# Attention of a three-stage kernel: head outputs formed transposed, with values and state as stationary operands in two column halves of TensorE

## The chip, the cores and the metric

The kernel runs on one core of one Trainium2 chip. The metric is the device time of one execution in microseconds, lower is better; the figure of a version is the median of its runs. Before the change it is 1055.29 us, the median of three runs (1050.0 to 1062.11).

## The reference

Three stages follow each other; only the first one matters here. It is a decaying linear attention with B = 4 batches, H = 8 heads, S = 768 steps and head size D = 48 (the decay is a complex number per step and channel, cut to a magnitude below 1):

```python
for t in range(S):
    ar, ai = (a_re_n[:, :, t, :, None], a_im_n[:, :, t, :, None])
    new_re = ar * S_re - ai * S_im
    new_im = ar * S_im + ai * S_re
    kv = np.einsum('bhd,bhe->bhde', k[:, :, t], v[:, :, t])
    S_re, S_im = (new_re + kv, new_im)
    y[:, :, t] = np.einsum('bhd,bhde->bhe', q[:, :, t], S_re)
```

Its output, 3072 tokens of 384 numbers, goes through a mixture of eight experts with a router, and then through a feed-forward layer of width 2048. All of it is float32.

## The kernel before, in words

The program runs five blocks one after the other, with all engines leaving one block before the next begins: `attention`, `step_by_step` (a check whether the fast form is allowed; its loop doesn't run for these inputs), `routing`, `experts`, `feed_forward`. Only `attention` changes in what it does.

In `attention` a first part turns the decays into logarithms and angles. Then come 24 chunks of 128 steps, n = 6 i + c for batch i and chunk c = 0 to 5 of that batch; the first 18 are a loop of three turns over a body of six chunks, the last six are written out. Every engine has its own `step(i, c, last)`, and semaphores tie them together. For a chunk n:

- TensorE (`pe`, L487 to L520) forms the scores of the eight heads (L492, into psA), the state's increment from k and v (L499, into psKV; not for c = 5), the sums of logarithms for chunk n + 2 (L472), and turns the rotated q and k of chunk n + 1 so that they lie transposed (`turn`, L474 to L485: four units u of four heads each, q and k in turn, into the three banks of psT). Then it forms the head outputs y in psY: for each head one product with the masked scores (L513) and, for c > 0, one with the state (L516) that adds to it. The fourth turning unit stands in the middle of y (L518). The stationary operand is the masked scores (128 columns) or the turned q (128 columns), the moving one v or state with 48 columns.
- ScalarE (`act`) forms two decay factors for chunk n + 2 (`decays`, L306 and L307), copies the four turned units of chunk n + 1 out of psT (`evacuate`, L315), and then copies y of chunk n to `x_sb` (L336).
- VectorE (`dve`) masks the scores (L409), updates the state (L421, L423), and rotates q of chunk n + 2 (L387, L392). GpSimd (`pool`) rotates k of chunk n + 2. SyncE (`sp`) loads q, k and v and, after every batch, stores its six chunks of `x_sb` (L239).

A product of float32 operands stands in the trace as two records on TensorE (PE) and two weight loads (PEld); a transposition as one of each. psY is a single bank: y of the next chunk waits (`y_ok`) until y of this one is copied.

```python
mm = pe.matmul(psY[:, h * D:(h + 1) * D], att[:, h], v_t[c % 2][:, h * D:(h + 1) * D],
               start=True, stop=(c == 0))
if c:
    mm = pe.matmul(psY[:, h * D:(h + 1) * D], qkT[c % 2][:, 0, h], state[c % 2][:, h],
                   start=False, stop=True)
if more and h == H // 2 - 1:
    turn(n + 1, (c + 1) % NC, (3,))
```

Of the kernel before, what the change touches and what calls it, by code (L numbers as in the profile page):

```python
# [18 lines left out]
NC = S // P  # L19
MID = P // 2  # L20
DM = H * D
BC = NC * DM
# [16 lines left out]
def attention(nc, ctx, qk, v, a_re, a_im, x_sb, x_all, x_saved, seen, ident, ones, causal):  # L39
# [18 lines left out]
    qk_t = [sb(f"qk{i}", [P, 2, DM]) for i in range(2)]  # L58
    v_t = [sb(f"v{i}", [P, DM]) for i in range(2)]
    decay = [sb(f"decay{i}", [P, 2, DM]) for i in range(2)]  # L60
# [3 lines left out]
    att = sb("att", [P, H, P])  # L64
    state = [sb(f"state{i}", [2 * D, H, D]) for i in range(2)]
    gT = sb("gT", [2 * D, B, H, GR])
# [27 lines left out]
    q_rotated = sem("q_rotated"); k_rotated = sem("k_rotated"); qk_tr = sem("qk_tr"); qk_ok = sem("qk_ok")  # L94
    score = sem("score"); masked = sem("masked"); y_sum = sem("y_sum"); y_ok = sem("y_ok")
    kv_sum = sem("kv_sum"); kv_read = sem("kv_read"); state_ok = sem("state_ok")
# [4 lines left out]
    def batch(b):  # L101
        return slice(b * NC, (b + 1) * NC)

    def across(t):
# [9 lines left out]
    with nc.Block() as block:  # L114
        @block.gpsimd
        def _(pool):
# [6 lines left out]
            pool.memset(causal[:], 1.0).then_inc(cdone, 1)  # L123
            pool.memset(half_pi[:], math.pi / 2).then_inc(cdone, 1)
            pool.wait_ge(cdone, 8)
            pool.affine_select(out=ident[:], in_=ident[:], compare_op=ALU.not_equal, fill=1.0, base=0,
# [57 lines left out]
            def step(i, c, last):  # L184
# [14 lines left out]
            with pool.Fori(0, B - 1) as i:  # L199
                for c in range(NC):  # L200
                    step(i, c, False)
            for c in range(NC):
                step(B - 1, c, True)

        @block.sync
        def _(sp):
            for b in range(B):
                for t, src, arrived in ((cos, a_re, re_in[b]), (sin, a_im, im_in[b])):
                    sp.dma_start(t[:, batch(b)], src[:, b].rearrange("p (c n) -> p c n", c=NC)).then_inc(arrived, 16)

            def load_qk(n, par):
                sp.dma_start(qk_t[par][:], qk[:, bass.ds(n, 1)].rearrange("p o r n -> p (o r) n")).then_inc(qk_in[par], 16)

            def load_v(n, par):
                sp.dma_start(v_t[par][:], flat(v[:, bass.ds(n, 1)])).then_inc(v_in[par], 16)
            for n in range(2):
                load_qk(n, n)
                load_v(n, n)
            for n in range(2):
                sp.wait_ge(q_rotated, n + 1)  # L220
                sp.wait_ge(k_rotated, n + 1)
                load_qk(n + 2, n)

            def step(i, c, last):
# [11 lines left out]
                if c == NC - 1:  # L236
                    sp.wait_ge(y_ok, n + 2)
                    sp.sem_inc(ticks["sp"])
                    sp.dma_start(tokens(x_all)[:, bass.ds(i * NC, NC)], x_sb[:, bass.ds(i * NC, NC)]).then_inc(x_saved, 16)  # L239
            with sp.Fori(0, B - 1) as i:  # L240
                for c in range(NC):
                    step(i, c, False)
            for c in range(NC):
                step(B - 1, c, True)

        @block.scalar
        def _(act):
# [49 lines left out]
            act.preload_act_table_set(LOG_EXP)  # L297
            act.sem_inc(y_ok)

            def decays(n, par, first):  # L300
# [6 lines left out]
                act.activation(decay[par][:, 1], psL[:, 0:DM], ACT.Exp, scale=-1.0).then_inc(e_ok, 1)  # L307

            def evacuate(n, c, par, first=False):

                if not first:
                    act.wait_ge(y_sum, n)
                for u in range(4):
                    act.wait_ge(qk_tr, n * 4 + u + 1)
                    act.activation(qkT[par][:, u % 2, 4 * (u // 2):4 * (u // 2) + 4, :],  # L315
                                   psT[(c * 4 + u) % 3][0:2 * D].rearrange("p (h t) -> p h t", h=4), ACT.Copy)\
                       .then_inc(qk_ok, 1)
# [11 lines left out]
            def step(i, c, last):  # L329
# [3 lines left out]
                if not (last and c + 1 >= NC):  # L333
                    evacuate(n + 1, (c + 1) % NC, (c + 1) % 2)
                act.wait_ge(y_sum, n + 2)
                act.activation(flat(x_sb[:, bass.ds(n, 1), 0:DM]), psY[:, 0:DM], ACT.Copy).then_inc(y_ok, 1)  # L336
            with act.Fori(0, B - 1) as i:
                for c in range(NC):
                    step(i, c, False)
            for c in range(NC):  # L340
                step(B - 1, c, True)

        @block.vector
        def _(dve):
# [52 lines left out]
            for n in range(2):  # L397
                dve.wait_ge(qk_in[n], 16)
                rotate_q(n, n, True)
            dve.wait_ge(g_tr, 1)  # L400
            dve.tensor_copy(gT[:].rearrange("p b h g -> p (b h g)"), psKV[0:2 * D, 0:B * H * GR]).then_inc(kv_read, 1)

            def attend(i, c):
# [8 lines left out]
                if c < CK:  # L412
                    m = i * CK + c + 1
                    g = gT[:, bass.ds(i, 1), :, c + 1:c + 2].rearrange("p o h g -> p (o h) g").broadcast_to([2 * D, H, D])
                    kv = psKV[0:2 * D, 0:DM].rearrange("p (h e) -> p h e", h=H)
                    new = state[(c + 1) % 2]
                    dve.wait_ge(kv_sum, m)
                    if c == 0:
                        dve.tensor_copy(new[:], kv).then_inc(kv_read, 1)
                    else:  # L420
                        dve.tensor_tensor(new[:], state[c % 2][:], kv, ALU.add).then_inc(kv_read, 1)  # L421
                    dve.wait_ge(kv_read, m + 1)
                    dve.tensor_tensor(new[:], new[:], g, ALU.mult).then_inc(state_ok, 1)  # L423
# [7 lines left out]
            with dve.Fori(0, B - 1) as i:  # L431
                for c in range(NC):
                    step(i, c, False)
            for c in range(NC):
                step(B - 1, c, True)

        @block.tensor
        def _(pe):
# [35 lines left out]
            def turn(n, c, units, first=False):  # L474
# [4 lines left out]
                for u in units:  # L479
                    if not (first and u < 3):  # L480
                        pe.wait_ge(qk_ok, n * 4 + u - 2)
                    for h in range(4):
                        src = (qrot, krot)[u % 2][c % 2][:, 4 * (u // 2) + h].rearrange("p r d -> p (r d)")
                        mm = pe.transpose(psT[(c * 4 + u) % 3][0:2 * D, h * P:(h + 1) * P], src, ident[:])
                    mm.then_inc(qk_tr, 1)  # L485

            def step(i, c, last):  # L487
# [8 lines left out]
                if c < CK:  # L496
                    pe.wait_ge(kv_read, i * CK + c + 1)
                    for h in range(H):
                        mm = pe.matmul(psKV[0:2 * D, h * D:(h + 1) * D], krot[c % 2][:, h].rearrange("p r d -> p (r d)"),  # L499
                                       v_t[c % 2][:, h * D:(h + 1) * D], start=True, stop=True)  # L500
                    mm.then_inc(kv_sum, 1)
# [30 lines left out]
            mm.then_inc(g_tr, 1)  # L532
            with pe.Fori(0, B - 1) as i:
                for c in range(NC):
                    step(i, c, False)
            for c in range(NC):
                step(B - 1, c, True)

# [16 lines left out]
def step_by_step(nc, ctx, qk, v, a_re, a_im, x_sb, x_all, x_saved, seen, y_steps, ones):  # L555
# [31 lines left out]
    with nc.Block() as block:  # L587
# [26 lines left out]
        def _(sp):  # L614
            sp.wait_ge(bad_ok, 1)
            with sp.If(outside(sp) > 0):
                sp.sem_inc(yrow_free)
                with sp.Fori(0, NC) as c:
                    with sp.Fori(0, P) as p:
# [4 lines left out]
                        for b in range(B):  # L624
# [9 lines left out]
                            sp.dma_start(vrow[:, b * H:(b + 1) * H].rearrange("p h e -> p (h e)"),  # L634
                                         v[bass.ds(p, 1), bass.ds(tile, 1)].rearrange("o t n -> (o t) n")
                                         .broadcast_to([D, DM])).then_inc(loaded, 16)
                        sp.wait_ge(y_row, n + 2)
# [834 lines left out]
```

## Time and profile before

| | |
|---|---|
| median of three runs | 1055.29 us (1050.0 to 1062.11) |
| span of the profiled execution, first to last instruction | 1055.7 us |
| TensorE busy (PE) | 901.6 us, 85% |
| weight loads (PEld) | 766.9 us, 73% |
| the 24 chunks of attention | about 127 to 334 us of the span |

The profile is of one execution. The span is what the page gives of its time; it lies 0.4 us above the median of the runs shown. "Idle before" is the time for which an engine did nothing ahead of an instruction, and the name behind the arrow is what ended that idle time. In a timeline, consecutive instructions of one line are merged into one row with their count; a row's start minus the next row's start of the same engine gives the pitch, since the durations of matmuls overlap.

### The profile page before, as it was taken

To read this page: it belongs to the slowest core of one execution; us is meant where nothing else is said; L and a number is where in the kernel's file an instruction comes from. 1 tells how busy PE (TensorE), PEld (TensorE's weight loads), DVE (VectorE), ACT (ScalarE), POOL (GpSimd) and SP (SyncE) were. 2 spreads that over 40 slices of the span, in tenths; PEclk is the share of its full clock that TensorE was granted. 3 is DMA by queue.
4 is the path that set the end of the run, shared out by engine and by line. 5 is a ranking of instruction groups with operands and counts; after the bars stand their busy time and mean duration, and the time that the engine had idled before them with its cause. 6 is when DMAs were issued, how large, how long until landed. Compare 5 with 4: busy or idle time off the path is not lost. (4 is left out here: it accounts for less than half of the span.)

```text
span 1055.7 us, 14915 instructions
## 1 busy us (share of the span) xinstructions
PE 901.6 (85%) x5358; PEld 766.9 (73%) x5359; DVE 534.7 (51%) x636; ACT 402.0 (38%) x504; POOL 313.2 (30%) x236
## 2 busy tenths in 40 slices
PE   0169699999997835999999489999989989989988
PEld 0015499999997315878787377978968969869778
DVE  6958455656563562111111058268087185383581
ACT  6687633334442610101111046165164262452460
POOL 8760244444442412122222113024032032040140
PEclk9999699999998966999999899999999999999999
DMA  9000112323222441254453100010100100100000
GB/s 383 20 0 0 31 49 72 127 74 106 92 73 81 211 193 61 101 198 164 153 188 121 60 30 1 23 38 0 60 0 15 45 0 15 45 0 22 8 1 30
DMA packets 22767, 76.27 MB, mean 72 GB/s; under 512 B 2418, under 2 KB 14708, under 8 KB 19412
## 3 DMA queue, kind: packets, MB, share of 16 engines
q1 hardware_dynamic: 20564, 69.23, 18.1%
q0 software_dynamic: 2176, 6.69, 2.0%
q8 instruction: 16, 0.26, 0.1%
q14 instruction: 11, 0.09, 0.0%
HBM read 63.32 MB, written 12.59 MB: 72 GB/s over the span
## 5 line engine op out<-in xcount | busy, mean ns | idle before, releaser
L1245 POOL TENSOR_TENSOR g_lo<-tb,g_hi 128x1024 fp32r<-128x1024 f32 x42 | 104.6, 2490 | 329.9 <-ACT g_hi L1276 316.8
L1355 PE MATMUL ps_ffn<-x_hi,w_ffn_hi 128*128 128x512 f32 x288 | 116.5, 404 | 27.5 <-DVE tb L1325 26.4
L1355 PE MATMUL ps_ffn<-w_ffn_hi,g_hi 128*128 128x384 f32 x384 | 129.3, 337 | 0.0
L1357 PE MATMUL ps_ffn<-w_ffn_hi,g_lo 128*128 128x384 f32 x384 | 128.4, 334 | 0.0
L1356 PE MATMUL ps_ffn<-w_ffn_lo,g_hi 128*128 128x384 f32 x384 | 128.3, 334 | 0.0
L1315 DVE TENSOR_SCALAR tb<-tb 128x1024 f32<-128x1024 f32 x48 | 39.8, 829 | 162.9 <-ACT tb L1264 162.9
L1357 PE MATMUL ps_ffn<-x_hi,w_ffn_lo 128*128 128x512 f32 x288 | 114.9, 399 | 0.0
L1356 PE MATMUL ps_ffn<-x_lo,w_ffn_hi 128*128 128x512 f32 x288 | 114.6, 398 | 0.0
L1175 PEld LDWEIGHTS ps_moe<-xT,w_expert 128*128 128x128 f32 x768 | 90.8, 197 | 6.5 <-issue 2.5
L1175 PE MATMUL ps_moe<-xT,w_expert 128*128 128x128 f32 x768 | 91.0, 280 | 2.1 <-issue 2.1
L1125 ACT ACTIVATE hid<-ps_moe 128x512 f32<-128x512 f32 x32 | 19.1, 597 | 185.9 <-PE ps_moe L1175 155.7
L1318 DVE SCALAR_TENSOR_TENSOR tb<-tb 128x1024 f32<-128x1024 f32 x48 | 87.7, 1827 | 1.6
L1355 PEld LDWEIGHTS ps_ffn<-x_hi,w_ffn_hi 128*128 128x128 f32 x288 | 55.6, 193 | 44.4 <-DVE tb L1325 31.4
L1185 PE MATMUL ps_moe<-w_expert,hid 128*128 128x384 f32 x256 | 85.2, 486 | 0.0
L1268 ACT ACTIVATE tb<-tb 128x1024 f32<-128x1024 f32 x48 | 50.9, 1061 | 86.5 <-DVE tb L1318 84.2
L170 POOL TENSOR_TENSOR qk<-qk,decay 128x384 f32<-128x384 f32 x24 | 30.7, 1281 | 152.3 <-ACT decay L307 152.3
L1355 PEld LDWEIGHTS ps_ffn<-w_ffn_hi,g_hi 128*128 128x128 f32 x384 | 72.1, 188 | 0.3 <-DVE g_lo L1332 0.3
L1356 PEld LDWEIGHTS ps_ffn<-w_ffn_lo,g_hi 128*128 128x128 f32 x384 | 72.1, 188 | 0.0
L1357 PEld LDWEIGHTS ps_ffn<-w_ffn_hi,g_lo 128*128 128x128 f32 x384 | 72.1, 188 | 0.0
L444 PE MATMUL ps_att<-logr,halves 128*7 128x384 f32 x48 | 20.2, 581 | 59.5 <-POOL logr L162 59.5
L1185 PEld LDWEIGHTS ps_moe<-w_expert,hid 128*128 128x128 f32 x256 | 47.4, 190 | 29.7
L513 PE MATMUL ps_att<-v,att 128*128 128x48 f32 x384 | 67.3, 267 | 0.1
(188 smaller groups left out, 1685.2 us busy)
## 6 DMA issues: line engine op xcount, KB each, us to landing
w_expert<-w_in SPq DMA_DIRECT2D x16, 1536.0 KB, 9.8
qk<-qk_in SPq DMA_DIRECT2D x24, 384.0 KB, 3.2
cos<-a_re_in SPq DMA_DIRECT2D x4, 1152.0 KB, 12.1
sin<-a_im_in SPq DMA_DIRECT2D x4, 1152.0 KB, 14.4
v<-v_in SPq DMA_DIRECT2D x24, 192.0 KB, 3.1
x_all<-x_sb SPq DMA_DIRECT2D x4, 1152.0 KB, 5.5
xg<-x_all SPq DMA_DIRECT2D x6, 768.0 KB, 4.6
out<-ob SPq DMA_DIRECT2D x24, 192.0 KB, 1.9
```

What stands on the lines that cost most here:

```text
L170: pool.tensor_tensor(k_c, k_c, decay[par][:, 1], ALU.mult).then_inc(ke_ok, 1)
L444: mm = pe.matmul(psG[b][0:GR, 0:DM], halves[:, GR - 1 - c:2 * GR - 1 - c], logr[:, b * NC + c], start=(c == 0), stop=(c == NC - 1))
L513: mm = pe.matmul(psY[:, h * D:(h + 1) * D], att[:, h], v_t[c % 2][:, h * D:(h + 1) * D], start=True, stop=(c == 0))
L1175: mm = pe.matmul(psH[:, f // 4, (f % 4) * P:(f % 4 + 1) * P], w1s[par][:, kk, f * P:(f + 1) * P], xT[:, kk], start=(kk == 0), stop=(kk == ...
L1185: mm = pe.matmul(psY[:, 0:DM], hid[:, f], w2s[par][:, f], start=(f == 0), stop=(f == KF1 - 1))
L1245: pool.tensor_tensor(g_lo[:, 2 * j:2 * j + 2], tb[j % TB][:], g_hi[:, 2 * j:2 * j + 2].bitcast(F32), ALU.subtract).then_inc(lo_ok, 1)
L1268: act.activation(tb[j % TB][:], tb[j % TB][:], ACT.Ln, bias=1.0, scale=0.5).then_inc(ln_ok, 1)
L1315: dve.tensor_scalar(t[:], t[:], CLAMP, None, ALU.min).then_inc(cl, 1)
L1318: dve.scalar_tensor_tensor(t[:], t[:], 2.0, t[:], ALU.add, ALU.mult).then_inc(n_ok, 1)
L1355: pe.matmul(out_ap, l_hi, r_hi, start=start, stop=False)
L1356: pe.matmul(out_ap, l_hi, r_lo, start=False, stop=False)
L1357: return pe.matmul(out_ap, l_lo, r_hi, start=False, stop=stop)
```

## The change

The products for y swap their operands. v and the state become stationary, padded from 48 to 64 columns per head, and the masked scores and the turned q move, with 128 columns. The output of a head is then 64 x 128 and lies transposed in psY: even heads in partitions 0 to 63, odd heads in 64 to 127, one pair of heads beside the next. ScalarE copies psY to a new tile `yT` (L359 of the new kernel), and one chunk later TensorE turns the four pairs back (`give_back`, L547) into a bank of psT, which so takes five units a chunk instead of four; ScalarE then copies 48 of every 64 columns to `x_sb` (`place`, L326). All four turning units of q and k now stand ahead of y. The loop of three turns is written out on every engine. GpSimd clears the two state tiles at the start; v is padded on the host and its load grows from 192 to 256 KB a chunk; the store of a batch is issued one step later on SyncE.

```diff
+DP = 64
-    v_t = [sb(f"v{i}", [P, DM]) for i in range(2)]
+    v_t = [sb(f"v{i}", [P, H, DP]) for i in range(2)]
-    state = [sb(f"state{i}", [2 * D, H, D]) for i in range(2)]
+    state = [sb(f"state{i}", [2 * D, H, DP]) for i in range(2)]
+    yT = [sb(f"yT{i}", [P, H // 2, P]) for i in range(2)]
...
+    def turn_unit(n, u):
+        return 5 * n + u
+
+    def back_unit(n):
+        return 5 * (n + 2) + 4
+
+    def wait_evacuated(eng, unit):
+        n, u = divmod(unit, 5)
+        if u < 4 and n < NT:
+            eng.wait_ge(qk_ok, 4 * n + u + 1)
+        elif u == 4 and n >= 2:
+            eng.wait_ge(x_ok, n - 1)
+        else:
+            wait_evacuated(eng, unit - 3)
...
+            for i in range(2):
+                pool.memset(state[i][:], 0.0).then_inc(pads, 1)
...
+            def place(n):
+                act.wait_ge(y_back, n + 1)
+                act.activation(x_sb[:, n, 0:DM].rearrange("p (h d) -> p h d", h=H),
+                               psT[back_unit(n) % 3].rearrange("p (h d) -> p h d", h=H)[:, :, 0:D], ACT.Copy)\
+                   .then_inc(x_ok, 1)
...
                 if not (last and c + 1 >= NC):
                     evacuate(n + 1, (c + 1) % NC, (c + 1) % 2)
+                if n:
+                    place(n - 1)
                 act.wait_ge(y_sum, n + 2)
-                act.activation(flat(x_sb[:, bass.ds(n, 1), 0:DM]), psY[:, 0:DM], ACT.Copy).then_inc(y_ok, 1)
-            with act.Fori(0, B - 1) as i:
-                for c in range(NC):
-                    step(i, c, False)
-            for c in range(NC):
-                step(B - 1, c, True)
+                act.activation(yT[c % 2][:], psY.rearrange("p (h t) -> p h t", h=H // 2), ACT.Copy).then_inc(yT_ok, 1)
+            for n in range(NT):
+                step(n // NC, n % NC, n // NC == B - 1)
+            place(NT - 1)
...
                     if not (first and u < 3):
-                        pe.wait_ge(qk_ok, n * 4 + u - 2)
+                        wait_evacuated(pe, turn_unit(n, u) - 3)
...
                 if more:
-                    turn(n + 1, (c + 1) % NC, range(3))
+                    turn(n + 1, (c + 1) % NC, range(4))
+                if n:
+                    give_back(n - 1)
                 if c:
                     pe.wait_ge(state_ok, i * CK + c)
-                pe.wait_ge(y_ok, n + 1)
+                if n:
+                    pe.wait_ge(yT_ok, n)
                 for h in range(H):
                     if h % 4 == 0:
                         pe.wait_ge(masked, 2 * n + h // 4 + 1)
-                    mm = pe.matmul(psY[:, h * D:(h + 1) * D], att[:, h], v_t[c % 2][:, h * D:(h + 1) * D],
-                                   start=True, stop=(c == 0))
+                    low = h % 2 * DP
+                    y = psY[low:low + DP, h // 2 * P:(h // 2 + 1) * P]
+                    mm = pe.matmul(y, v_t[c % 2][:, h], att[:, h], start=True, stop=(c == 0))
                     if c:
-                        mm = pe.matmul(psY[:, h * D:(h + 1) * D], qkT[c % 2][:, 0, h], state[c % 2][:, h],
-                                       start=False, stop=True)
-                    if more and h == H // 2 - 1:
-                        turn(n + 1, (c + 1) % NC, (3,))
+                        mm = pe.matmul(y, state[c % 2][:, h], qkT[c % 2][:, 0, h], start=False, stop=True)
                 mm.then_inc(y_sum, 1)
+
+            def give_back(n):
+
+                pe.wait_ge(yT_ok, n + 1)
+                wait_evacuated(pe, back_unit(n) - 3)
+                for pair in range(H // 2):
+                    mm = pe.transpose(psT[back_unit(n) % 3][:, pair * P:(pair + 1) * P], yT[n % 2][:, pair], ident[:])
+                mm.then_inc(y_back, 1)
```

TensorE before, in the middle of y of a chunk with c > 0 (shapes are the output's partitions and columns):

```order
L513 MATMUL ps_att<-v,att 128x48
L516 MATMUL ps_att<-state,qkT 128x48
L481 REGISTER_ALU
L484 MATMUL ps_att<-ident,krot 96x128 [waits qk_ok]
L484 MATMUL ps_att<-ident,krot 96x128 x3
L512 REGISTER_ALU
L513 MATMUL ps_att<-v,att 128x48 [waits masked]
L516 MATMUL ps_att<-state,qkT 128x48
```

The fourth turning unit stands between the fourth and the fifth head of y, so that half of y lies between it and the copy it waits for.

TensorE after, from the third turning unit of such a chunk to the first head of y:

```order
L503 MATMUL ps_att<-ident,qrot 96x128 [waits x_ok]
L503 MATMUL ps_att<-ident,qrot 96x128 x3
L503 MATMUL ps_att<-ident,krot 96x128 [waits qk_ok]
L503 MATMUL ps_att<-ident,krot 96x128 x3
L547 MATMUL ps_att<-ident,yT 128x128 [waits qk_ok,yT_ok]
L547 MATMUL ps_att<-ident,yT 128x128 x3
L537 MATMUL ps_att<-att,v 64x128 [waits masked,yT_ok,state_ok]
L539 MATMUL ps_att<-qkT,state 64x128
```

The fourth unit and the turning back of the chunk before now follow the third unit directly, and y has nothing between its heads.

ScalarE before, from the last copy of a chunk's turned units to the first copy of the next chunk's:

```order
L315 ACTIVATE qkT<-ps_att 96x512 [waits qk_tr]
L336 ISA [waits y_sum]
L336 ACTIVATE x_sb<-ps_att 128x384
L302 REGISTER_ALU
L306 ACTIVATE decay<-ps_att 128x384 [waits ke_ok,qe_ok,l_sum]
L307 ACTIVATE decay<-ps_att 128x384
L314 ISA [waits y_sum]
L315 ACTIVATE qkT<-ps_att 96x512 [waits qk_tr]
```

ScalarE after, the same stretch:

```order
L336 ACTIVATE qkT<-ps_att 96x512 [waits qk_tr] x3
L326 ACTIVATE x_sb<-ps_att 128x384 [waits y_back]
L359 ACTIVATE yT<-ps_att 128x512 [waits y_sum]
L321 ACTIVATE decay<-ps_att 128x384 [waits ke_ok,qe_ok,l_sum]
L322 ACTIVATE decay<-ps_att 128x384
L336 ACTIVATE qkT<-ps_att 96x512 [waits qk_tr,y_sum]
```

ScalarE has one copy more a chunk; the two decay factors still stand ahead of the first copy of turned q.

## Rows read from the trace of the kernel before

**Rows 1.** Page, part 1: busy time, share of the span, instructions, by engine.
```profile
PE 901.6 (85%) x5358; PEld 766.9 (73%) x5359; DVE 534.7 (51%) x636; ACT 402.0 (38%) x504; POOL 313.2 (30%) x236
```

**Rows 2.** Busy time by stretch: chunks with c = 2, 5, 0; all dense chunks.
```profile
core 0: us, PE busy (x) PEld busy (x) DVE busy (x) ACT busy (x) POOL busy (x), PEclk, DMA share, GB/s
156.77:165.85 9.08, 9.08 (x85) 8.75 (x84) 5.38 (x7) 3.41 (x7) 3.55 (x3) 1.00 0.24 67
174.93:182.62 7.69, 7.69 (x68) 7.36 (x68) 4.27 (x5) 3.41 (x7) 3.56 (x3) 1.00 0.26 79
182.62:189.92 7.30, 7.30 (x69) 6.97 (x68) 4.45 (x7) 3.41 (x7) 1.75 (x2) 1.00 0.73 244
133.50:334.00 200.50, 200.40 (x1788) 192.40 (x1786) 117.69 (x152) 77.79 (x160) 78.69 (x66) 0.99 0.26 79
```

**Rows 3.** Timeline of one chunk (c = 2), 156.8 to 166 us: start, duration, instruction.
```profile
156.77 2.02 PE L492 MATMUL ps_att<-qkT 96*128 96x128 f32 x16
...
158.62 1.48 PE L499 MATMUL ps_att<-v,krot 128*96 128x48 f32 x16
158.82 0.69 DVE L409 TENSOR_TENSOR att<-ps_att,causal 128x512 f32<-128x512 f32 x1 [0.20 <-PE ps_att L492]
159.94 0.88 PE L472 MATMUL ps_att<-logr,tri_l 128*128 x2
...
160.66 0.60 PE L484 MATMUL ps_att<-ident,qrot 128*96 128x128 f32 x4
...
160.86 0.49 ACT L306 ACTIVATE decay<-ps_att 128x384 f32<-128x384 f32 x1 [3.30 <-PE ps_att L472]
...
161.53 0.60 PE L484 MATMUL ps_att<-ident,qrot 128*96 128x128 f32 x4
161.61 1.57 ACT L315 ACTIVATE qkT<-ps_att 96x512 f32<-96x512 f32 x3
...
161.97 0.32 PE L513 MATMUL ps_att<-v,att 128*128 128x48 f32 x2
...
163.69 0.61 PE L484 MATMUL ps_att<-ident,krot 128*96 128x128 f32 x4
164.13 0.32 PE L513 MATMUL ps_att<-v,att 128*128 128x48 f32 x2
...
164.33 0.59 ACT L315 ACTIVATE qkT<-ps_att 96x512 f32<-96x512 f32 x1 [1.15 <-PE ps_att L484]
...
165.85 0.34 PE L492 MATMUL ps_att<-qkT 96*128 96x128 f32 x1
```

**Rows 4.** Timeline of ScalarE and TensorE at 116 us, ahead of the first chunk.
```profile
116.06 0.48 ACT L307 ACTIVATE decay<-ps_att 128x384 f32<-128x384 f32 x1
...
116.68 0.98 PE L472 MATMUL ps_att<-logr,tri_l 128*128 128x384 f32 x1 [6.03 <-ACT decay L307]
```

**Rows 5.** Timeline of TensorE in the router, 346.3 to 349.2 us, two stretches.
```profile
346.09 1.45 PE L883 MATMUL ps_route<-xrT,wr 128*9 128x512 f32 x3
...
346.95 0.59 PE L883 MATMUL ps_route<-xrT,wr 128*9 128x512 f32 x1
347.47 1.53 PE L876 MATMUL ps_route<-ident,xr 128*128 128x128 f32 x12
348.94 0.41 PE L892 MATMUL ps_route<-ident,work 9*128 9x9 f32 x4
```

**Rows 6.** Timeline at the end of attention, 333 to 335 us.
```profile
333.56 0.39 PE L516 MATMUL ps_att<-state,qkT 96*128 96x48 f32 x2
333.99 0.49 ACT L336 ACTIVATE x_sb<-ps_att 128x384 f32<-128x384 f32 x1 [5.16 <-PE ps_att L516]
334.56 0.40 SPq L239 DMA_DIRECT2D x_all<-x_sb  x1
```

**Rows 7.** Timeline of GpSimd at the start of the program.
```profile
1.36 0.20 POOL L121 MEMSET tri_l<- 128x128 f32 x1
...
6.08 4.03 POOL L154 TENSOR_TENSOR logr<-cos 128x2304 f32<-128x2304 f32 x1 [1.39 <-DMA cos<-a_re_in]
```

More of the change, by code:

```diff
@@ L94, in attention @@
     q_rotated = sem("q_rotated"); k_rotated = sem("k_rotated"); qk_tr = sem("qk_tr"); qk_ok = sem("qk_ok")
-    score = sem("score"); masked = sem("masked"); y_sum = sem("y_sum"); y_ok = sem("y_ok")
+    score = sem("score"); masked = sem("masked"); y_sum = sem("y_sum"); yT_ok = sem("yT_ok"); y_back = sem("y_back"); x_ok = sem("x_ok"); pads = sem("pads")
     kv_sum = sem("kv_sum"); kv_read = sem("kv_read"); state_ok = sem("state_ok")
@@ L198, in step @@
                     rotate_k(n + 2, c % 2, free)
-            with pool.Fori(0, B - 1) as i:
-                for c in range(NC):
-                    step(i, c, False)
-            for c in range(NC):
-                step(B - 1, c, True)
+            for n in range(NT):
+                step(n // NC, n % NC, n // NC == B - 1)
         @block.sync
@@ L214, in load_v @@
             def load_v(n, par):
-                sp.dma_start(v_t[par][:], flat(v[:, bass.ds(n, 1)])).then_inc(v_in[par], 16)
+                sp.dma_start(v_t[par][:].rearrange("p h d -> p (h d)"), flat(v[:, bass.ds(n, 1)])).then_inc(v_in[par], 16)
             for n in range(2):
@@ L222, in _, with save @@
                 load_qk(n + 2, n)
+            def save(i):
+                sp.wait_ge(x_ok, (i + 1) * NC)
+                sp.dma_start(tokens(x_all)[:, i * NC:(i + 1) * NC], x_sb[:, i * NC:(i + 1) * NC]).then_inc(x_saved, 16)
             def step(i, c, last):
@@ L235, in step @@
                     load_v(n + 2, c % 2)
[L236 to L244, printed above, removed]
+                if c == 0 and i:
+                    save(i - 1)
+            for n in range(NT):
+                step(n // NC, n % NC, n // NC == B - 1)
+            save(B - 1)
         @block.scalar
@@ L297, in _ @@
             act.preload_act_table_set(LOG_EXP)
-            act.sem_inc(y_ok)
             def decays(n, par, first):
@@ L315, in evacuate @@
                     act.activation(qkT[par][:, u % 2, 4 * (u // 2):4 * (u // 2) + 4, :],
-                                   psT[(c * 4 + u) % 3][0:2 * D].rearrange("p (h t) -> p h t", h=4), ACT.Copy)\
+                                   psT[turn_unit(n, u) % 3][0:2 * D].rearrange("p (h t) -> p h t", h=4), ACT.Copy)\
                        .then_inc(qk_ok, 1)
@@ L334, in step @@
                     evacuate(n + 1, (c + 1) % NC, (c + 1) % 2)
+                if n:
+                    place(n - 1)
                 act.wait_ge(y_sum, n + 2)
-                act.activation(flat(x_sb[:, bass.ds(n, 1), 0:DM]), psY[:, 0:DM], ACT.Copy).then_inc(y_ok, 1)
-            with act.Fori(0, B - 1) as i:
[L338 to L341, printed above, removed]
+                act.activation(yT[c % 2][:], psY.rearrange("p (h t) -> p h t", h=H // 2), ACT.Copy).then_inc(yT_ok, 1)
+            for n in range(NT):
+                step(n // NC, n % NC, n // NC == B - 1)
+            place(NT - 1)
         @block.vector
@@ L400, in _ @@
             dve.wait_ge(g_tr, 1)
+            dve.wait_ge(pads, 2)
             dve.tensor_copy(gT[:].rearrange("p b h g -> p (b h g)"), psKV[0:2 * D, 0:B * H * GR]).then_inc(kv_read, 1)
@@ L415, in attend @@
                     kv = psKV[0:2 * D, 0:DM].rearrange("p (h e) -> p h e", h=H)
-                    new = state[(c + 1) % 2]
+                    new, old = state[(c + 1) % 2][:, :, 0:D], state[c % 2][:, :, 0:D]
                     dve.wait_ge(kv_sum, m)
                     if c == 0:
-                        dve.tensor_copy(new[:], kv).then_inc(kv_read, 1)
+                        dve.tensor_copy(new, kv).then_inc(kv_read, 1)
                     else:
-                        dve.tensor_tensor(new[:], state[c % 2][:], kv, ALU.add).then_inc(kv_read, 1)
+                        dve.tensor_tensor(new, old, kv, ALU.add).then_inc(kv_read, 1)
                     dve.wait_ge(kv_read, m + 1)
-                    dve.tensor_tensor(new[:], new[:], g, ALU.mult).then_inc(state_ok, 1)
+                    dve.tensor_tensor(new, new, g, ALU.mult).then_inc(state_ok, 1)
             def step(i, c, last):
@@ L430, in step @@
                     rotate_q(n + 2, c % 2, False)
[L431 to L435, printed above, removed]
+            for n in range(NT):
+                step(n // NC, n % NC, n // NC == B - 1)
         @block.tensor
@@ L480, in turn @@
                     if not (first and u < 3):
-                        pe.wait_ge(qk_ok, n * 4 + u - 2)
+                        wait_evacuated(pe, turn_unit(n, u) - 3)
                     for h in range(4):
                         src = (qrot, krot)[u % 2][c % 2][:, 4 * (u // 2) + h].rearrange("p r d -> p (r d)")
-                        mm = pe.transpose(psT[(c * 4 + u) % 3][0:2 * D, h * P:(h + 1) * P], src, ident[:])
+                        mm = pe.transpose(psT[turn_unit(n, u) % 3][0:2 * D, h * P:(h + 1) * P], src, ident[:])
                     mm.then_inc(qk_tr, 1)
@@ L499, in step @@
                         mm = pe.matmul(psKV[0:2 * D, h * D:(h + 1) * D], krot[c % 2][:, h].rearrange("p r d -> p (r d)"),
-                                       v_t[c % 2][:, h * D:(h + 1) * D], start=True, stop=True)
+                                       v_t[c % 2][:, h, 0:D], start=True, stop=True)
                     mm.then_inc(kv_sum, 1)
@@ L532, in _ @@
             mm.then_inc(g_tr, 1)
[L533 to L537, printed above, removed]
+            for n in range(NT):
+                step(n // NC, n % NC, n // NC == B - 1)
+            give_back(NT - 1)
 E_N, F1 = 8, 1024
@@ L633, in _ @@
                                              allow_slow_non_contiguous=True).then_inc(loaded, 16)
-                            sp.dma_start(vrow[:, b * H:(b + 1) * H].rearrange("p h e -> p (h e)"),
-                                         v[bass.ds(p, 1), bass.ds(tile, 1)].rearrange("o t n -> (o t) n")
-                                         .broadcast_to([D, DM])).then_inc(loaded, 16)
+                            sp.dma_start(vrow[:, b * H:(b + 1) * H],
+                                         v[bass.ds(p, 1), bass.ds(tile, 1)].rearrange("o t (h e) -> (o t) h e", e=DP)
+                                         [:, :, 0:D].broadcast_to([D, H, D])).then_inc(loaded, 16)
                         sp.wait_ge(y_row, n + 2)
@@ L1456 @@
     ins["qk_in"] = np.stack([by_step("q"), by_step("k")], axis=2)
-    ins["v_in"] = by_step("v")
+    ins["v_in"] = np.pad(by_step("v").reshape(P, NT, H, D), ((0, 0), (0, 0), (0, 0), (0, DP - D))).reshape(P, NT, H * DP)
     route = np.concatenate([inputs["moe_w_gate"], inputs["moe_w_skip"][:, None]], axis=1)
```

## The prediction

> **What bounds the kernel now.** I read the busy times of the page first: TensorE is busy for 85% of the span and its weight loads for 73% [rows 1], which says only that it is the engine to look at. The busy times by stretch then say where. Over the 200 us of the dense chunks TensorE is busy for 200.4 of 200.5 us at a granted clock of 0.99 (the level of 2.4 GHz), and its weight loads for 96%, while VectorE stands at 59%, ScalarE and GpSimd at 39% [rows 2]. So the chunks are bound by TensorE's stream and by nothing else, and the next block begins only when it ends: a microsecond saved or added on TensorE in a chunk is one of the total. The 24 chunks are 20 with a state term (16 of 9.08 us, four of 7.69 us with c = 5, which form no increment) and four with c = 0 of 7.30 us.
>
> The timeline of one chunk splits the 9.08 us by starts [rows 3]: scores 156.77 to 158.62, 1.85 us for 16 records; increment to 159.94, 1.32 for 16; sums of logarithms to 160.66, 0.72; turning units 1 to 3 to 161.97, 1.31; half of y to 163.69, 1.72; unit 4 to 164.13, 0.44; the other half to 165.85, 1.72. So y is 3.44 us and everything else 5.64.
>
> What sets a record's pitch? Those of y come every 3.44/32 = 0.1075 us though only 48 columns move; those of the increment also move 48 columns, but their weights have 96 columns, and they come every 1.32/16 = 0.0825. With few columns moving, the weight load sets the pitch, some 0.025 us for 32 columns; for 64 columns that gives 0.058 as an estimate. A transposition moves 128 columns over a 96-column weight and comes every (161.53 - 160.66)/8 = 0.109, above the 0.0825 of such a weight: here the moving columns set it.
>
> **The change part by part.**
>
> *The products of y.* The same 32 records a chunk (16 for c = 0) remain. A weight of 64 columns costs 0.058, but 128 columns now move, 0.109. If the records still follow one another, y costs 32 x 0.109 = 3.49 us, 0.05 more than now: shorter weight loads alone buy nothing. All gain must come from the two column halves working side by side, which no row here shows. The bounds are none at all, 3.49 us, and every record beside another, 1.75. The order of the records chooses between them. For c > 0 all four records of a head (scores twice, state twice) lie in the same half, then come four in the other half. Records of one half add to the same outputs with new weights each time, so they must follow each other; if records also start in program order, as all in the timeline do, a record of the other half is next only at the border of two heads. Then one record in four is hidden: 8 heads x 3 x 0.109 = 2.62 us. If the weights at the border are loaded only when the last record of the head before has started, the border still costs 0.058: 8 x (3 x 0.109 + 0.058) = 3.08 us. For c = 0 (two records a head) the two are 8 x 0.109 = 0.87 and 8 x 0.167 = 1.34. I take the middle, 2.85 and 1.10, having no row for either.
>
> *Turning back.* Four transpositions with 128-column weights, 4 x 0.1075 to 0.109 = 0.44 us a chunk; I take 0.45. They sit between the turning units and y, on the path.
>
> *The fourth unit, moved.* Before, it waited for the copy of the first unit, and half of y lay between. Now TensorE reaches it at 161.97 in the measured chunk. ScalarE is then in the decay factors (160.86) and begins the first copies at 161.61, three at a pitch of (1.57 - 0.59)/2 = 0.49, each 0.59 long [rows 3]; the first ends at 162.20. From the end of such an instruction to TensorE's start pass 116.68 - 116.54 = 0.14 us [rows 4], so unit 4 starts at 162.34: a stall of 0.37. The turning back waits for the second copy, 162.69 + 0.14 = 162.83, when unit 4 is through at 162.78: 0.05 more. Queued behind the waiting unit are the turning back, y and the next scores, so all 0.42 us are paid, in 22 chunks; the last two have no decay factors and their copies start at once. Bounds: nothing, and 0.44 + 0.59 if ScalarE is late by a whole copy more.
>
> *Switching between column halves and the whole array.* Each chunk now goes in and out of it. The router's rows have such a switch: the products with 9-column weights come every (346.95 - 346.09)/2 = 0.43 us, but from the last to the first full-width transposition it is 347.47 - 346.95 = 0.52, 0.09 more; and the 12 transpositions take 348.94 - 347.47 = 1.47 instead of 12 x 0.109 = 1.31, 0.16 more, on entering and leaving [rows 5]. A return trip is so 0.25 us. Bounds: 0, and 0.5 if each way costs that much. The Trainium skill has a rule on it: "TensorEngine Tiling (Array Packing)", section "Key Properties", says that a change of the tiling mode, not of the tile alone, drains TensorE. The rows agree with a price in either direction; without the rule I would still have charged 0.25.
>
> *ScalarE.* One copy more a chunk (some 0.5 us) beside 3.41 of 9.08 busy [rows 2]; it waits for TensorE anyway. y of the next chunk needs psY's copy, which runs during the scores: cost nothing. If TensorE had no scores to do there, it would be 0.14 + 0.59 a chunk. VectorE's second mask is through at 158.82 + 0.69 = 159.51, before y begins [rows 3].
>
> *The rest.* Writing out the loop removes register and semaphore work from a TensorE without idle time: nothing. The two clears on GpSimd are at most four times a 128 x 128 clear of 0.20 each, 1.6 us, and the engine idles 1.39 us there until its first load is in [rows 7]: nothing, at worst 0.2. The larger load of v stays beside a DMA share of 0.26 [rows 2]. At the end, y's copy starts at 333.99 and is 0.49 long; the store follows [rows 6]. Now stand between a copy of 0.59, 0.14 to TensorE, a unit of four transpositions of 0.60 from start to end [rows 3] and 0.04 back to ScalarE (333.95 to 333.99 [rows 6]): 1.37 us more, paid once.
>
> *The sum.* A chunk with state: 5.64 + 0.42 + 0.45 + 0.25 + 2.85 = 9.61, against 9.08: +0.53. With c = 0: 6.76 + 1.10 = 7.86 against 7.30: +0.56. The 24: 20 x 0.53 + 4 x 0.56 = 12.8; less 2 x 0.42 for the last two; plus 1.37 at the end: +13.3 us on the span of 1055.7, so 1069.0. The median of the runs shown is 0.4 below that span, which I neglect.
>
> **Rivals.**
>
> *No overlap at all:* the halves follow one another, so the change doesn't do what its layout is for. y 3.49, chunk +1.17 (c = 0: +1.21): 28.2 - 0.8 + 1.4 = +28.8, 1084.5 us. For it: no row shows two records at once. Against: nothing in the trace excludes it.
>
> *Full overlap, not slower:* TensorE starts a record of the free half ahead of waiting ones, so that y is 1.75. Chunk -0.57 (c = 0, with 0.87: +0.33): -11.4 + 1.3 - 0.8 + 1.4 = -9.5, 1046 us; without the 0.25 for switching another 6 less, 1040. The point from which it decides: y below 9.08 - 6.76 = 2.32 us a chunk. The Trainium skill has two sentences on this: "TensorEngine Tiling (Array Packing)", section "Theoretical Speedup", gives up to twofold where a dimension is 64 or less, which would be this rival; "TensorE: Matmul & The Clock Gate", section "Part 3: Packing small matmuls", has matmuls start and end strictly in program order, which would be one in four. No row of this trace shows either. For the rival from the rows: weight loads are started ahead of the records that use them. Against: records themselves never overtake in the timeline.
>
> *A price for each change of half:* as if each of the eight borders drained the array, 0.1 us (of the 0.09 and 0.16 above): 24 x 0.8 = 19 us on top of no overlap, 1104 us. The return trip in the rows is between widths, not between places of one width, so I give it little.
>
> **How the numbers follow.** Overlap at the borders 0.5 (1063.5 with 2.62, 1074.6 with 3.08), none 0.28, full 0.15, a price for each border 0.07. The forecast is 1069. The likeliest case's own range is 1060 to 1078; to leave out no more than 2 in 10 it must reach to no overlap and to full overlap: 1046 to 1086. A measurement of this kernel tells about 1% from no change, that is 1044.7 and 1065.8. Faster: most of full overlap, 0.11, and 0.01 for a stall hidden besides. Same: the lower part of the border case, 0.2, and the rest of full overlap, 0.04. Slower: the rest, 0.64.
>
> **What would show it.** The pitch of the records of y over a chunk: 0.109 throughout, or near 0 to 0.06 at every fourth; the span from the first of them to the next scores, 2.6 to 3.1 us. An idle time of TensorE of about 0.4 us ahead of the fourth unit, ended by ScalarE's copy, in 22 chunks. A gap of 0.1 to 0.2 us on entering and leaving y. A granted clock still near 1.00, the level of 2.4 GHz, as in [rows 2]. I am wrong if y takes under 2.3 us, if the fourth unit doesn't wait, or if the time moves outside the 24 chunks.

## The result, and the profile after

The changed kernel takes 1047.43 us (median of 19 runs, 1044.61 to 1051.24) against 1056.45 us before (19 runs); the ratio is 0.9923, 95% interval 0.9905 to 0.9942. It is 9.0 us faster where 13 us slower had been forecast. The rival of full overlap had 1046 us.

The first line of the page for the changed kernel, which answers to [rows 1]:

```profile
PE 891.8 (85%) x5454; PEld 738.5 (70%) x5455; DVE 537.3 (51%) x636; ACT 411.2 (39%) x528; POOL 316.5 (30%) x238
```

The 96 records more are the four transpositions of 24 chunks. The busy times of the changed kernel by stretch: the chunks with c = 2, 5 and 0 as in [rows 2], a stretch ahead of the chunks, and from the first score to the check behind attention (columns as in [rows 2]):

```profile
156.67:165.29 8.62, 8.49 (x88) 7.41 (x86) 5.50 (x7) 3.79 (x8) 3.71 (x4) 1.00 0.27 78
173.92:181.17 7.25, 7.12 (x73) 6.04 (x71) 4.39 (x5) 3.79 (x8) 3.72 (x4) 1.00 0.32 93
181.17:188.85 7.68, 7.55 (x72) 6.47 (x70) 4.97 (x7) 3.79 (x8) 2.77 (x3) 1.00 0.30 85
75.00:81.00 6.00, 5.42 (x12) 1.23 (x12) 0.00 (x0) 0.87 (x1) 0.53 (x1) 0.72 0.00 0
128.54:329.11 200.57, 195.08 (x1918) 169.85 (x1917) 122.98 (x159) 87.67 (x184) 81.46 (x66) 0.98 0.29 88
```

The same last two stretches of the kernel before:

```profile
75.00:80.00 5.00, 4.32 (x13) 1.28 (x14) 0.00 (x0) 0.94 (x1) 0.62 (x1) 1.00 0.00 0
126.96:336.06 209.10, 206.94 (x1822) 198.94 (x1821) 120.23 (x159) 78.27 (x160) 78.69 (x66) 0.97 0.25 77
```

A chunk with state takes 8.63 us instead of 9.08 (7.25 instead of 7.69 for c = 5), but one with c = 0 takes 7.69 instead of 7.30. From the first score to the check (`step_by_step`) the two executions differ by 209.10 - 200.57 = 8.5 us, and from the check to the end they take 719.6 and 719.1 us, so the gain lies in the chunks. Of the 8.5 us, 0.8 can't be told from the clock: the first chunk takes 11.65 us before and 10.87 after at a mean granted clock of 0.61 in both, so part of it at the lower level of 1.2 GHz, behind a stretch (110 to 127 us) in which TensorE was busy for 8.5 and 7.2 of 17 us. The prediction had counted that chunk as 7.30 us.

The changed kernel's first score comes 1.6 us later. That is the granted clock ahead of the chunks: 0.72 at 75 to 81 us, a mean of the levels of 1.2 and 2.4 GHz, against 1.00. Twelve products there take 5.64 us instead of 3.96, in both kernels behind 2.3 us of idle time. The change doesn't touch this code, and why the clock differs isn't shown.

The chunk of [rows 3] in the timeline of the changed kernel:

```profile
156.67 2.05 PE L511 MATMUL ps_att<-qkT 96*128 96x128 f32 x16
...
158.56 1.48 PE L518 MATMUL ps_att<-v,krot 128*96 128x48 f32 x16
159.87 0.88 PE L491 MATMUL ps_att<-logr,tri_l 128*128 128x384 f32 x2
...
160.59 0.60 PE L503 MATMUL ps_att<-ident,qrot 128*96 128x128 f32 x4
...
160.79 0.49 ACT L321 ACTIVATE decay<-ps_att 128x384 f32<-128x384 f32 x1 [3.42 <-PE ps_att L491]
161.46 0.60 PE L503 MATMUL ps_att<-ident,qrot 128*96 128x128 f32 x4
161.54 2.05 ACT L336 ACTIVATE qkT<-ps_att 96x512 f32<-96x512 f32 x4
...
162.19 0.64 PE L503 MATMUL ps_att<-ident,krot 128*96 128x128 f32 x4
...
162.77 0.63 PE L547 MATMUL ps_att<-ident,yT 128*128 128x128 f32 x4
163.33 0.45 PE L537 MATMUL ps_att<-att,v 128*64 128x128 f32 x4
...
163.60 0.40 PE L539 MATMUL ps_att<-qkT,state 96*64 96x128 f32 x4
163.82 0.44 PE L537 MATMUL ps_att<-att,v 128*64 128x128 f32 x4
...
165.29 0.94 PE L511 MATMUL ps_att<-qkT 96*128 96x128 f32 x6
```

Two things are to be seen. The products of y, two records each, come as four records every 0.22 us: the program writes two records of L537, two of L539 for one head and then the same for the next, but the trace shows four of L537 and then four of L539. Two heads run beside each other, and the second starts ahead of records that are written before it. y takes 165.29 - 163.33 = 1.96 us, edges included. And the fourth unit begins at 162.19 where the third ends its 0.44 at 161.90: TensorE stands still for 0.29 us, and for another 0.14 ahead of the turning back (162.63 to 162.77). The waits of the changed kernel between 130 and 320 us name the releaser of the first of these (the row counts the weight load's own idle time); for the second they name none, and what it waits for is taken from the experiments on the stalls:

```profile
PEld ps_att L503 <- ACT qkT L336: 8.1, 21, 0.4
```

### The profile page after: what moved, and what is told of

Same layout as the page of the kernel before. It is cut to its first block and busy times, and to the rows that moved or that the text cites. A ratio compares the mean times of both kernels' runs of the same rounds, so it can differ in the third digit from the quotient of the medians.

```text
span 1048.2 us, 14571 instructions
## 1 busy us (share of the span) xinstructions
PE 891.8 (85%) x5454; PEld 738.5 (70%) x5455; DVE 537.3 (51%) x636; ACT 411.2 (39%) x528; POOL 316.5 (30%) x238
## 5 line engine op out<-in xcount | busy, mean ns | idle before, releaser
L463 PE MATMUL ps_att<-logr,halves 128*7 128x384 f32 x48 | 23.2, 651 | 58.1 <-POOL logr L181 58.1
L1321 ACT ACTIVATE ob<-ps_ffn 128x384 f32<-128x384 f32 x24 | 11.8, 492 | 140.2 <-PE ps_ffn L1383 140.2
```

The lines of the kernel that those rows point to most:

```text
L463: mm = pe.matmul(psG[b][0:GR, 0:DM], halves[:, GR - 1 - c:2 * GR - 1 - c], logr[:, b * NC + c], start=(c == 0), stop=(c == NC - 1))
```

## The experiments

Theory after the result: a record may start as soon as its own column half is free, ahead of records of the other half that are written before it; and the rest of the chunk pays for stalls behind ScalarE's copies and for switching. Rivals: a 64-column product is itself faster whichever half it uses; the written order matters; the loop's removal gives the gain. Lengths of chunks below are from the start of a chunk's first score product to that of the next chunk, in the timeline. Every length of a chunk is of one profiled execution; in the changed kernel it repeats within 0.01 us from batch to batch (the first chunk and the last two aside). Where a total is of a single run, the reading rests on the chunks.

**The loop written out, nothing else.** Kernel before, on each of the five engines:

```diff
-            with pe.Fori(0, B - 1) as i:
-                for c in range(NC):
-                    step(i, c, False)
-            for c in range(NC):
-                step(B - 1, c, True)
+            for n in range(NT):
+                step(n // NC, n % NC, n // NC == B - 1)
```

> The kernel before with its chunk loop written out on all five engines and nothing else changed. If the gain of the change is all in the overlap of the column halves: chunk 9.08 us as before, ratio 1.000 within 0.003. Rival: part of the 9 us comes from the loop's register and semaphore work, ratio 0.992 to 0.998.

Measured: 1057.23 us against 1056.64, ratio 1.0014 (0.9986 to 1.0041); chunks 9.08, 7.69 and 7.29 us. Writing out the loop gives nothing. TensorE had no idle time there to win.

**All heads in one half.** Odd heads are written over even ones, so half of the outputs are left out and the later blocks get other tokens; the chunks alone are compared. (The unused half of `yT` is cleared once, and ScalarE copies only the used one.)

```diff
-                    low = h % 2 * DP
+                    low = 0
```

> All eight heads write to the lower column half (odd heads over even ones, so half of the outputs are left out and the experts get other tokens: only the chunks are compared). If the gain is two halves side by side, the records follow at 0.109 us: y 16 x 0.109 = 1.75 us longer, chunk with state 8.63 + 1.75 = 10.4 us, c = 0 7.69 + 0.87 = 8.56. Rival: a product with a 64-column weight is itself twice as fast, whichever half it uses: 8.63 and 7.69 as in the changed kernel.

Measured: chunks of 10.33 us with state and 8.55 with c = 0, 1.70 and 0.86 more than in the changed kernel. The timeline of TensorE in this run, the first rows of y and the score behind it:

```profile
147.58 0.43 PE L539 MATMUL ps_att<-att,v 128*64 128x128 f32 x2
147.85 0.38 PE L541 MATMUL ps_att<-qkT,state 96*64 96x128 f32 x2
148.07 0.38 PE L539 MATMUL ps_att<-att,v 128*64 128x128 f32 x2
...
151.24 0.49 PE L513 MATMUL ps_att<-qkT 96*128 96x128 f32 x2
```

The same 0.22 us now hold two records, not four, in the written order: 0.11 us each, and y takes 3.66 us. The 64-column weights alone buy nothing, as [rows 3] had said (a record of 128 moving columns costs 0.109); the second half is the whole gain, and without it the change would have cost some 30 us: 24 x (10.33 - 9.08). That odd heads share their outputs with even ones here isn't the reason for the 0.11: with sixteen and sixteen, below, the heads of one half write apart and come at 0.11 as well.

**Written order alternating between the halves.** For each pair of heads: scores of both, then state of both.

```diff
-                for h in range(H):
...
+                for pair in range(H // 2):
...
+                    for t in range(2):
+                        mm = pe.matmul(ys[t], v_t[c % 2][:, 2 * pair + t], att[:, 2 * pair + t], start=True, stop=(c == 0))
+                    if c:
+                        for t in range(2):
+                            mm = pe.matmul(ys[t], state[c % 2][:, 2 * pair + t], qkT[c % 2][:, 0, 2 * pair + t],
+                                           start=False, stop=True)
```

> The products of y are written head by head alternating between the two column halves (scores of both heads of a pair, then state of both), everything else as in the changed kernel. If a record may start as soon as its own half is free, ahead of earlier records of the other half, the written order makes no difference: chunk with state 8.63 us as in the changed kernel, ratio to before 0.992 within 0.003. If the changed kernel still lost some overlap to the written order, y falls below its 1.96 us and the chunk by up to 0.2 us, ratio 0.988.

Measured: 1048.59 us, ratio 0.9932 (0.9907 to 0.9957), chunks 8.57, 7.19 and 7.69 us. A chunk with state is 0.06 us shorter than in the changed kernel, which the total doesn't show. The written order of four and four already had all but that.

**Sixteen records of one half, then sixteen of the other.**

```diff
-                    low = h % 2 * DP
-                    y = psY[low:low + DP, h // 2 * P:(h // 2 + 1) * P]
+                    low = h // 4 * DP
+                    y = psY[low:low + DP, h % 4 * P:(h % 4 + 1) * P]
```

> Heads 0 to 3 go to the lower column half and 4 to 7 to the upper, in this order, so that 16 records of one half stand ahead of the 16 of the other (8 and 8 for c = 0); the copy to x_sb is permuted to match. If a record of the free half overtakes any number of earlier ones, the chunk stays at 8.63 us. If it overtakes at most a few, the halves hardly overlap: y some 3.4 us in place of 1.96, chunk up to 10.1 us, total some 30 us above the changed kernel.

Measured: chunks of 9.94 and 8.17 us (c = 0), 1077.03 us in a single run. The timeline of TensorE, y of one chunk around its middle:

```profile
176.44 0.38 PE L537 MATMUL ps_att<-att,v 128*64 128x128 f32 x2
176.66 0.38 PE L539 MATMUL ps_att<-qkT,state 96*64 96x128 f32 x2
176.88 0.44 PE L537 MATMUL ps_att<-att,v 128*64 128x128 f32 x4
177.10 0.44 PE L539 MATMUL ps_att<-qkT,state 96*64 96x128 f32 x4
177.37 0.38 PE L537 MATMUL ps_att<-att,v 128*64 128x128 f32 x2
```

Eight records in the middle come at half the pitch, all others at 0.11. So the last four of the lower half run beside the first four of the upper one, and no more: a record passes at most three that are written before it. 28 pitches in place of 16 are 12 x 0.109 = 1.31 us, and the chunk is 9.94 - 8.63 = 1.31 longer. (The records don't name their half; that it is four and four follows from the pitch, the count and the written order.) The wait for the second mask stands at this border too, ahead of head 4; it isn't the limit, since two of the three borders of the next run have no such wait and show the same.

**Eight and eight.**

```diff
-                    low = h % 2 * DP
-                    y = psY[low:low + DP, h // 2 * P:(h // 2 + 1) * P]
+                    low, pair = h // 2 % 2 * DP, h // 4 * 2 + h % 2
+                    y = psY[low:low + DP, pair * P:(pair + 1) * P]
```

> Heads 0 and 1 go to the lower half, 2 and 3 to the upper, 4 and 5 to the lower, 6 and 7 to the upper: 8 records of one half (4 for c = 0) before the next 8; the copy to x_sb is permuted and in two instructions. If a record of the free half can start at most with the fourth-last of the other, as the run with 16 and 16 looks, three borders overlap four against four: 20 pitches of 0.109 in place of 16, chunk 8.63 + 0.44 = 9.07 us, and c = 0, with groups of four, stays at 7.69. If the reach is 8 records or more, 8.63 and 7.69; if it is in products and not in records, c = 0 changes too.

Measured: chunks of 9.18 us with state and 7.74 with c = 0. The timeline of TensorE, y from its start to behind its third border:

```profile
151.79 0.43 PE L539 MATMUL ps_att<-att,v 128*64 128x128 f32 x2
152.06 0.38 PE L541 MATMUL ps_att<-qkT,state 96*64 96x128 f32 x2
152.28 0.44 PE L539 MATMUL ps_att<-att,v 128*64 128x128 f32 x4
152.50 0.44 PE L541 MATMUL ps_att<-qkT,state 96*64 96x128 f32 x4
152.78 0.44 PE L539 MATMUL ps_att<-att,v 128*64 128x128 f32 x4
...
153.28 0.44 PE L539 MATMUL ps_att<-att,v 128*64 128x128 f32 x4
...
153.78 0.38 PE L539 MATMUL ps_att<-att,v 128*64 128x128 f32 x2
```

Four alone, then eight at each of three borders, then four alone: 20 pitches, as a reach of four has it. y is 154.31 - 151.79 = 2.52 us, 0.56 above 1.96 instead of the 0.44 of four pitches; the other 0.1 lies in the pauses at the borders (the second four of each eight take 0.28 us instead of 0.22). The reach isn't counted in heads: with c = 0 a head has two records, and groups of four still overlap fully. Whether it counts records or products isn't told apart, against what the expectation says: a product is two records in both kinds of chunk. Nor is a count told apart from a time, since all records here move 128 columns.

**The stalls: the sums of logarithms as filling.** TensorE forms them between the third and the fourth unit, ScalarE the decay factors between its third and fourth copy (`evacuate` now takes the units as an argument).

```diff
-                if not (last and c + 2 >= NC):
-                    log_sums(n + 2, False)
                 more = not (last and c + 1 >= NC)
                 if more:
-                    turn(n + 1, (c + 1) % NC, range(4))
+                    turn(n + 1, (c + 1) % NC, range(3))
+                if not (last and c + 2 >= NC):
+                    log_sums(n + 2, False)
+                if more:
+                    turn(n + 1, (c + 1) % NC, (3,))
...
+                if not (last and c + 1 >= NC):
+                    evacuate(n + 1, (c + 1) % NC, (c + 1) % 2, units=range(3))
                 if not (last and c + 2 >= NC):
                     decays(n + 2, c % 2, False)
                 if not (last and c + 1 >= NC):
-                    evacuate(n + 1, (c + 1) % NC, (c + 1) % 2)
+                    evacuate(n + 1, (c + 1) % NC, (c + 1) % 2, units=(3,))
```

> The sums of logarithms stand between the third and the fourth turning unit, and ScalarE forms the decay factors between its third and fourth copy. If TensorE's idle time of 0.30 us ahead of the fourth unit and 0.14 us ahead of the turning back is ScalarE's late first copy, it goes: chunk 8.63 - 0.44 = 8.19 us in 22 chunks, about 9.5 us in all, some 1038 us, ratio to before 0.983. Rival: the decay factors come 2 us later, the rotation of the next q and k too, and TensorE waits for that instead ahead of the first unit: no gain.

Measured: 1038.24 us, ratio 0.9839 (0.9801 to 0.9876), 9.2 us below the changed kernel. The busy times of this run in one chunk with state, and a row of its waits between 140 and 300 us:

```profile
162.98:171.08 8.10, 8.10 (x88) 7.43 (x86) 5.40 (x8) 3.79 (x8) 3.72 (x4) 1.00 0.28 83
```

```profile
PE ps_att L505 <- POOL krot L194: 1.3, 3, 0.4
```

TensorE is busy for all of the 8.10 us: the stalls are gone. The chunk is 0.53 us shorter where 0.44 was expected. Most of the rest lies at the sums of logarithms: to the unit behind them pass 0.65 us (167.50 to 168.15), against 0.72 in the changed kernel (159.87 to 160.59); why is not shown. The rival shows in one place only: chunks with c = 5, which have no increment, take 7.37 us instead of 7.25, with a wait of 0.4 us for GpSimd's rotated k.

**The stalls: ScalarE's order alone.** As before, but TensorE keeps the changed kernel's order.

> TensorE's order as in the changed kernel; only ScalarE forms the decay factors after its third copy in place of ahead of the first. If the stall ahead of the fourth unit comes from the decay factors standing ahead of the copies, the first copy starts 0.64 us after the first transposition and ends 0.59 later, plus 0.14 to TensorE: 1.37, against 1.31 at which TensorE gets there. Stalls of 0.06 and 0.05 remain of 0.30 and 0.14: chunk with state 8.63 - 0.33 = 8.3 us. Rival: the copy itself is too slow for three banks in a row, whatever stands ahead of it, and only the filling by the sums of logarithms helps: 8.6 us.

Measured: chunks of 8.37, 7.21 and 7.42 us. The timeline of TensorE from the third unit to the turning back:

```profile
161.88 0.60 PE L505 MATMUL ps_att<-ident,qrot 128*96 128x128 f32 x4
162.35 0.64 PE L505 MATMUL ps_att<-ident,krot 128*96 128x128 f32 x4
162.93 0.63 PE L549 MATMUL ps_att<-ident,yT 128*128 128x128 f32 x4
```

The decay factors ahead of the copies are the cause of 0.26 us of the stalls, all of it ahead of the fourth unit, where 0.03 are left. The 0.14 ahead of the turning back (162.35 + 0.44 to 162.93) stay, against the 0.05 expected. ScalarE's first copy starts at 161.71; the second, 0.49 behind it and 0.59 long, ends at 162.79, 0.14 before the turning back starts. That fits the wait for the second copy, so the three banks, as the cause of this stall. The total of its single run, 1047.72 us, is no lower than the changed kernel's median, though its chunks end 4 us sooner; one run doesn't show 4 us within the changed kernel's spread of 6.6.

**The switch, doubled.** The fourth unit and the turning back go between heads 3 and 4.

```diff
-                    turn(n + 1, (c + 1) % NC, range(4))
-                if n:
-                    give_back(n - 1)
+                    turn(n + 1, (c + 1) % NC, range(3))
...
+                    if h == H // 2 - 1:
+                        if more:
+                            turn(n + 1, (c + 1) % NC, (3,))
+                        if n:
+                            give_back(n - 1)
```

> The fourth turning unit and the turning back stand in the middle of y, between heads 3 and 4: the two stalls (0.30 and 0.14) go, and the array is switched to halves and back a second time. If a return trip costs 0.4 us, as the gaps at the edges of y in the changed kernel add up to, the chunk with state stays at 8.6 us. If the gaps were waits for something else, only the stalls go: 8.2 us.

Measured: chunks of 8.49 us, 1043.35 us in a single run. The timeline of TensorE at the second switch:

```profile
149.63 0.44 PE L537 MATMUL ps_att<-qkT,state 96*64 96x128 f32 x4
150.00 0.64 PE L503 MATMUL ps_att<-ident,krot 128*96 128x128 f32 x4
150.48 0.60 PE L550 MATMUL ps_att<-ident,yT 128*128 128x128 f32 x4
151.01 0.45 PE L535 MATMUL ps_att<-att,v 128*64 128x128 f32 x4
```

The stalls are gone here too (0.43 us), but the chunk is only 0.14 shorter: the second return trip costs 0.43 - 0.14 = 0.29 us, close to the 0.25 taken from [rows 5] and below the 0.4 expected.

**The best of these together.** Filling and the alternating order.

> The sums of logarithms ahead of the fourth unit and the products written alternating between the halves, together. The first alone gave chunks of 8.10 us, the second alone 8.57 in place of 8.63. If they add up: 8.04 us, about 1.2 us less in all than the first alone, 1037 us, ratio to before 0.983.

Measured: 1036.77 us, ratio 0.9831 (0.9799 to 0.9863); chunks of 8.05 us. The fastest version of the study, 1.7% below the kernel before.

## Why the prediction was wrong, point by point

**What bounds the kernel** held: the chunks' TensorE time decides, and the 8.5 us between the first score and the check came through to the end (719.6 and 719.1 us behind it).

**The pitch** held: no gain from shorter weights; 0.11 us a record in one half, and all of the gain in the overlap (the experiment with all heads in one half).

**The step that failed** is the order of the records in "The products of y": that records of the two halves also start in program order, so that one in four is hidden at the border of two heads. It stood on the timeline of a kernel that never has a free half, where nothing could have overtaken. The runs show in its place that a record of the free half passes up to three written before it. With the program's four and four this is full overlap: y 1.96 us a chunk with its edges, where the prediction had 2.85 with the edges counted apart. The chunk came out at 8.63 us instead of 9.61, and with c = 0 at 7.69 instead of 7.86: 20 x 0.98 + 4 x 0.17 = 20.3 us, which takes the forecast of 1069.0 to 1048.7, against 1047.43 measured. That this is 1.3 us off is in part luck: from the span of 1055.7 it is 7.0 us of gain, where 9.0 were measured, with an interval of 6.1 to 10.0. The rival of full overlap, given 0.15, had the right mechanism and 8.51 and 7.63 us for the two chunks.

The rule that I set beside the failed step is in the Trainium skill, "TensorE: Matmul & The Clock Gate", section "Part 3: Packing small matmuls": matmuls start strictly in program order. Starts in these runs don't agree (four of L537 ahead of two of L539 that are written before two of them). The Trainium skill's gain of up to twofold, "TensorEngine Tiling (Array Packing)", section "Theoretical Speedup", agrees: 3.66 us against 1.96.

**Turning back, the stalls, the switch** were right in mechanism and near in size. The stalls are 0.29 + 0.14 = 0.43 us against 0.37 + 0.05 = 0.42; two runs remove them, and ScalarE's order alone removes 0.26. That the sum agrees to 0.01 is luck. The turning back takes 0.44 us. The switch shows as three gaps: 0.12 us between the turning back and y (163.33 - 162.77 - 0.44), 0.22 within y (1.96 - 16 x 0.109) and 0.04 in the scores (1.89 against 1.85), 0.38 in all where 0.25 was taken; the doubled one cost 0.29.

**ScalarE and the rest** held: its added copies hide, and writing out the loop gives nothing. The end of attention, for which I had 1.37 us more, shows in these rows of the changed kernel's timeline:

```profile
325.76 0.60 ACT L359 ACTIVATE yT<-ps_att 128x512 f32<-128x512 f32 x1 [1.48 <-PE ps_att L539]
...
327.62 0.40 SPq L242 DMA_DIRECT2D x_all<-x_sb  x1
```

From the first copy to the store's issue pass 1.86 us, against 0.57 in [rows 6]: 1.29 more.

**The chances** were the second fault: 0.64 on slower rested on an assumption that no row bore, and I had written down myself that y below 2.32 us decides. By the prediction's own measure of 1% (1044.7 to 1065.8) the measured 1047.43 is the middle case, "same", which had 0.24; that it is faster than before, by 0.8%, is told by 19 runs of each kernel.

## What to carry to other kernels

Two products whose stationary operands take 64 columns each ran side by side here, in float32, with their outputs in partitions 0 to 63 and 64 to 127; write them so that no more than four records (two float32 products) of one half stand together, which is as far as these runs show the overlap to reach. Count the price beside it: a switch out of the halves and back cost 0.29 to 0.38 us, and work that stands between a release and the wait for it hides that wait, so that moving it out brings a stall: keep something between them. Where a forecast hangs on an order that no row can show, give the bounds and share the chances between them, and don't choose the middle.

## What the runs showed of the hardware that I had not expected

TensorE started a record ahead of up to three that are written before it when its column half was free: eight records came at half the pitch at the one border of sixteen and sixteen, and at each of the three of eight and eight. In full overlap the two halves' records together come every 0.055 us (four in 0.22).
